# An attention kernel's direct path: four sink columns instead of 32, masks from constants, the sink bias in one tile

## The diff under test

The direct path holds for exactly four sinks now, and four sink columns stand where 32 stood: the keys are 128 + 5 x 132 = 788 columns, the scores of a tile 260 columns, the folded scores 132. The masks are made from the constant 4. The loaded limits are read by `limits()`, called behind the first two tiles' maxima, for the flag alone. The sink bias matmul is left in the second tile of each pair only. In the hunks left out, the key buffers are placed by `K_ROOM` instead of `4 * K_COLS` bytes, and the buffer of `bias_2` goes.

```diff
@@ -29,10 +29,11 @@
 CHUNK = 512
 NCHUNK = ROWS // CHUNK
 VT = CHUNK // P
-SINKS = 32
+SINKS = 4
 WIN = 2 * P
 STEP = P + SINKS
 K_COLS = P + (TILES - 1) * STEP
+K_ROOM = -(-4 * K_COLS // 32) * 32
 FOLD = P + SINKS
 FIRST_Q = (slice(0, 2 * P), slice(2 * P, SEQ))
 FIRST_K = (slice(0, P + STEP), slice(P + STEP, K_COLS))
...
@@ -753,30 +753,17 @@
             dve.tensor_scalar(tri_r[:, :], col[:, :], line[:, 0:1], None, ALU.is_le).then_inc(s_mask, 1)
             dve.tensor_scalar(tri_c[:, :], col[:, :], line[:, 0:1], None, ALU.is_ge).then_inc(s_mask, 1)
             dve.tensor_scalar(line[:, 1:2], line[:, 0:1], float(HD), float(-HD), ALU.is_ge, ALU.mult).then_inc(s_mask, 1)
+            dve.tensor_scalar(keep[:, :], col[:, :], float(SINKS), None, ALU.is_lt).then_inc(s_mask, 1)
             dve.wait_ge(s_mask, 3)
             dve.tensor_tensor(line[:, 2:3], line[:, 1:2], line[:, 0:1], ALU.add).then_inc(s_mask, 1)
             dve.wait_ge(s_mask, 4)
+            dve.tensor_tensor(keep[:, :], keep[:, :], tri_r[:, :], ALU.max).then_inc(s_mask, 1)
+            dve.wait_ge(s_mask, 5)
             dve.tensor_scalar(turned[:, :], col[:, :], line[:, 2:3], NEG, ALU.is_ge, ALU.mult).then_inc(s_mask, 1)
-
-            dve.wait_ge(s_lims, 32)
-            dve.tensor_copy(words[:, :], lims_i[:, :]).then_inc(s_lims, 1)
-            dve.wait_ge(s_lims, 33)
-            low, high = (words[:, :].rearrange("p (l w) -> p w l", w=2)[:, w, :] for w in range(2))
-            dve.scalar_tensor_tensor(lims[:, :], low, 0.0, high, ALU.is_lt, ALU.add).then_inc(s_lims, 1)
-            dve.wait_ge(s_lims, 34)
-            dve.scalar_tensor_tensor(lims[:, :], lims[:, :], 2.0 ** 32, low, ALU.mult, ALU.add).then_inc(s_lims, 1)
-            dve.wait_ge(s_lims, 35)
-            dve.tensor_scalar(keep[:, :], col[:, :], lims[:, 0:1], None, ALU.is_lt).then_inc(s_mask, 1)
-            dve.tensor_scalar(line[:, 3:4], line[:, 2:3], lims[:, 0:1], None, ALU.is_lt).then_inc(s_mask, 1)
             dve.wait_ge(s_mask, 6)
-            dve.tensor_tensor(keep[:, :], keep[:, :], tri_r[:, :], ALU.max).then_inc(s_mask, 1)
+            dve.tensor_scalar(bias_0[:, :], keep[:, :], NEG, -NEG, ALU.mult, ALU.add).then_inc(s_bias, 1)
             dve.wait_ge(s_mask, 7)
-            dve.tensor_scalar(bias_1[:, :], turned[:, :], line[:, 3:4], -NEG, ALU.mult, ALU.add).then_inc(s_bias, 1)
-            dve.wait_ge(s_mask, 8)
-            dve.tensor_scalar(bias_0[:, :], keep[:, :], NEG, -NEG, ALU.mult, ALU.add).then_inc(s_bias, 1)
-            dve.tensor_scalar(line[:, 3:4], line[:, 3:4], NEG, -NEG, ALU.mult, ALU.add).then_inc(s_mask, 1)
-            dve.wait_ge(s_mask, 9)
-            dve.tensor_scalar(bias_2[:, :], col[:, :], 0.0, line[:, 3:4], ALU.mult, ALU.add).then_inc(s_bias, 1)
+            dve.tensor_scalar(bias_1[:, :], turned[:, :], -NEG, None, ALU.add).then_inc(s_bias, 1)
 
             for part, (q_cols, k_cols) in enumerate(zip(FIRST_Q, FIRST_K)):
                 dve.wait_ge(s_first_hi, 2 * part + 1)
@@ -786,10 +773,20 @@
                 dve.tensor_tensor(k_lo[0][:, k_cols], k_raw[:, k_cols], k_hi[0][:, k_cols].bitcast(F32),
                                   ALU.subtract).then_inc(s_first_lo, 1)
 
-            dve.tensor_scalar(unfit[:, 0:1], lims[:, 1:2], float(P), None, ALU.not_equal).then_inc(s_general, 1)
-            dve.wait_ge(s_general, 1)
-            dve.scalar_tensor_tensor(general[:, :], lims[:, 0:1], float(SINKS), unfit[:, 0:1], ALU.is_gt,
-                                     ALU.max).then_inc(s_general, 1)
+            def limits():
+
+                dve.wait_ge(s_lims, 32)
+                dve.tensor_copy(words[:, :], lims_i[:, :]).then_inc(s_lims, 1)
+                dve.wait_ge(s_lims, 33)
+                low, high = (words[:, :].rearrange("p (l w) -> p w l", w=2)[:, w, :] for w in range(2))
+                dve.scalar_tensor_tensor(lims[:, :], low, 0.0, high, ALU.is_lt, ALU.add).then_inc(s_lims, 1)
+                dve.wait_ge(s_lims, 34)
+                dve.scalar_tensor_tensor(lims[:, :], lims[:, :], 2.0 ** 32, low, ALU.mult, ALU.add).then_inc(s_lims, 1)
+                dve.wait_ge(s_lims, 35)
+                dve.tensor_scalar(unfit[:, 0:1], lims[:, 1:2], float(P), None, ALU.not_equal).then_inc(s_general, 1)
+                dve.wait_ge(s_general, 1)
+                dve.scalar_tensor_tensor(general[:, :], lims[:, 0:1], float(SINKS), unfit[:, 0:1], ALU.not_equal,
+                                         ALU.max).then_inc(s_general, 1)
 
             def maxima(m, i):
 
@@ -868,6 +865,7 @@
 
             for i in range(2):
                 maxima(i, i)
+            limits()
             pair(0, 0, True, False)
             pair(0, 1, False, False)
             for n in range(1, PAIRS - 1):
@@ -1105,8 +1103,8 @@
                         rows = slice(h * HD, (h + 1) * HD)
                         if part == 0 and i == 0:
                             pe.matmul(s_ps[0][:, h, 0:P], ident_b[:, :], bias_0[:, :], start=False, stop=False)
-                        elif part == 0:
-                            pe.matmul(s_ps[i % 2][:, h, P:FOLD], (bias_1 if i == 1 else bias_2)[rows, :],
+                        elif part == 0 and i == 1:
+                            pe.matmul(s_ps[1][:, h, P:FOLD], bias_1[rows, :],
                                       ident_b[rows, h * HD:h * HD + SINKS], start=False, stop=False)
 
             def turn_probs(m, i):
@@ -1188,7 +1186,7 @@
             pe.wait_ge(s_ident, 2)
             pe.wait_ge(s_identb, 1)
             pe.wait_ge(s_clear, 1)
-            pe.wait_ge(s_bias, 3)
+            pe.wait_ge(s_bias, 2)
             for i in range(2):
                 scores(i, i, 0, 0)
             pair(0, 0, True, False)
```

More of the change, by code:

```diff
@@ L110, in attn_moe_gmlp @@
         k_raw = at("k_raw", o + 3072, [P, K_COLS], F32)
-        o += 3072 + 4 * K_COLS
+        o += 3072 + K_ROOM
         v_raw = [at(f"v_raw{b}", o + 3072 * b, [P, TILES, P], F32) for b in range(2)]
@@ L129, in attn_moe_gmlp @@
         bias_1 = at("bias_1", o + 256, [P, P], BF16)
-        bias_2 = at("bias_2", o + 512, [P, P], BF16)
-        o += 768
+        o += 512
         v_sink = [at(f"v_sink{b}", o + 512 * b, [P, P], F32) for b in range(2)]
@@ L135, in attn_moe_gmlp @@
         k_lo_1 = at("k_lo1", o, [P, K_COLS], F32R)
-        assert o + 4 * K_COLS <= stage_at, (o, stage_at)
+        assert o + K_ROOM <= stage_at, (o, stage_at)
         o = z_at + GT * DM * 4
@@ L142, in attn_moe_gmlp @@
         o += 12288
-        k_hi = [at(f"k_hi{b}", o + 4 * K_COLS * b, [P, K_COLS], F32R) for b in range(2)]
-        k_lo = [at("k_lo0", o + 8 * K_COLS, [P, K_COLS], F32R), k_lo_1]
-        assert o + 12 * K_COLS <= xt_at
+        k_hi = [at(f"k_hi{b}", o + K_ROOM * b, [P, K_COLS], F32R) for b in range(2)]
+        k_lo = [at("k_lo0", o + 2 * K_ROOM, [P, K_COLS], F32R), k_lo_1]
+        assert o + 3 * K_ROOM <= xt_at
         g_rel = at("g_rel", stage_at, [P, SEQ], F32)
```

## The computation

```python
# q, k, v: 2 x 8 heads x 768 x 64, float32
scores = scale * np.matmul(q, k.transpose(0, 1, 3, 2))
pos = np.arange(S)
is_sink = pos[None, :] < int(n_sink)
rel = pos[:, None] - pos[None, :]
in_window = (rel >= 0) & (rel < int(window))
scores = np.where(is_sink | in_window, scores, -1000000000.0)
a = np.exp(scores - np.max(scores, axis=-1, keepdims=True))
a = a / (np.sum(a, axis=-1, keepdims=True) + 1e-09)
x = np.matmul(a, v)        # then heads side by side, 1536 rows x 512
# first block: theta = x @ w_theta; zr, zi = x cos(theta), x sin(theta)
#   u = x + w_tok_r @ zr + w_tok_i @ zi;  x2 = u + relu(u @ w_ch)
# second block: h = relu(x2 @ w_in), halves u and v, v normalised and mixed by
#   w_spatial + b_spatial;  out = (u * v) @ w_out
```

## Baseline

| what | us |
|---|---|
| time, median of 3 runs | 457.25 (455.58 to 458.42) |
| the profiled execution, span | 454.5 |
| PE busy | 431.5 (95%) |
| PE weight loads busy | 368.7 (81%) |
| DVE, ACT, POOL busy | 227.4, 168.3, 189.4 |
| PE busy between 0 and 14 us | 3.04 |
| PE busy between 30 and 60 us | 29.20 |

### Profiler output for the unedited kernel

The page is one execution under the profiler, slowest core; times in us unless marked ns, Lnnn a source line. Parts: engine busy times, 40 slices in busy tenths (PEclk is TensorE's granted clock), DMA queues, the critical chain, the costliest instruction groups (busy, mean ns, idle before and its releaser), DMA issues.

```text
span 454.5 us, 7202 instructions
## 1 busy us (share of the span) xinstructions
PE 431.5 (95%) x2712; PEld 368.7 (81%) x2712; DVE 227.4 (50%) x470; ACT 168.3 (37%) x420; POOL 189.4 (42%) x130
## 2 busy tenths in 40 slices
PE   0999999999978999999999999999999999999997
PEld 0676777777656889999999997887887889999885
DVE  5557887777636997233322646516415303333222
ACT  2436656656623983233323104325213211111221
POOL 3399987892000038886664400000000174442442
PEclk9999999999997999999999999999999999999999
DMA  3743545421000002003100023000002000000222
GB/s 117 278 149 124 203 147 163 150 84 43 1 2 5 1 3 91 0 1 134 52 2 0 1 99 143 1 0 1 0 0 93 0 0 1 0 0 0 93 93 92
DMA packets 9443, 26.94 MB, mean 59 GB/s; under 512 B 1216, under 2 KB 2240, under 8 KB 9408
## 3 DMA queue, kind: packets, MB, share of 16 engines
q1 hardware_dynamic: 7776, 21.24, 13.3%
q0 software_dynamic: 1344, 5.24, 3.2%
q10 hardware_dynamic: 288, 0.00, 0.0%
HBM read 23.33 MB, written 3.15 MB: 58 GB/s over the span
## 4 chain that ended last, share of the span: by engine, by line
PE 85%; POOL 6%; DVE 3%; DMA 2%; ACT 2%; issue 1%; ACTq 0%; SPq 0%; DVEq 0%; POOLq 0%
PE ps L1082 23%; PE ps L1084 22%; PE ps L1083 22%; PE ps L1139 6%; PE ps L1100 5%; PE ps L1118 2%; PE ps L1152 1%; PE ps L1146 1%; DMA lims_i<-in_window 1%; DMA k_raw<-in_k_t 1%; POOL th_lo L454 1%; POOL k_lo L428 1%; POOL q_lo L430 1%; PE ps L1120 1%; DVE x2l L1003 0%
## 5 line engine op out<-in xcount | busy, mean ns | idle before, releaser
L1082 PE MATMUL ps<-tok_hi,zl 128*128 128x384 f32 x192 | 64.2, 335 | 0.2 <-POOL zl L471 0.2
L1083 PE MATMUL ps<-tok_lo,zh 128*128 128x384 f32 x192 | 64.1, 334 | 0.0
L1084 PE MATMUL ps<-tok_hi,zh 128*128 128x384 f32 x192 | 64.1, 334 | 0.0
L529 ACT ACTIVATE probs<-ps,neg_max 128x160 f32<-128x160 f32 (+1 forms) x96 | 37.1, 399 | 44.7 <-DVE neg_max L806 44.5
L471 POOL TENSOR_TENSOR zl<-cos_sb,zh 128x768 fp32r<-128x768 f32 x8 | 18.9, 2368 | 64.2 <-ACT zh L637 64.2
L977 DVE TENSOR_TENSOR x_t<-ps,x_t 128x768 f32<-128x768 f32 x16 | 15.3, 957 | 58.9 <-PE ps L1084 58.8
L503 POOL DMA_DIRECT2D wo_raw<-in_moe_w_out x1 | 0.8, 782 | 86.0 <-PE ps L1084 86.0
L1082 PEld LDWEIGHTS ps<-tok_hi,zl 128*128 128x128 f32 x192 | 36.0, 188 | 0.6 <-POOL zl L471 0.6
L1083 PEld LDWEIGHTS ps<-tok_lo,zh 128*128 128x128 f32 x192 | 36.0, 188 | 0.0
L1084 PEld LDWEIGHTS ps<-tok_hi,zh 128*128 128x128 f32 x192 | 36.0, 188 | 0.0
L498 POOL TENSOR_TENSOR vl<-vn_sb,vh 128x768 fp32r<-128x768 f32 x8 | 19.6, 2446 | 37.2 <-ACT vh L687 37.2
(11 more groups left out here) (150 smaller groups left out, 1138.9 us busy)
## 6 DMA issues: line engine op xcount, KB each, us to landing
tok_raw<-in_w_tok SPq DMA_DIRECT2D x6, 768.0 KB, 6.8
k_raw<-in_k_t SPq DMA_DIRECT2D x8, 464.0 KB, 5.4
q_raw<-in_q_t SPq DMA_DIRECT2D x8, 384.0 KB, 3.6
v_raw<-in_v_p SPq DMA_DIRECT2D x8, 384.0 KB, 3.0
out<-o_sb SPq DMA_DIRECT2D x12, 256.0 KB, 2.0
sp_raw<-in_w_sp SPq DMA_DIRECT2D x3, 768.0 KB, 6.0
in_raw<-in_moe_w_in POOLq DMA_DIRECT2D x1, 2048.0 KB, 8.4
th_raw<-in_moe_w_theta POOLq DMA_DIRECT2D x1, 1024.0 KB, 5.6
```

Source lines behind the costliest of these rows:

```text
L529: act.activation(probs[i % 2][:, cols, h], s_ps[i % 2][:, h, cols], ACT.Exp, bias=neg_max[:, i % 2, h:h + 1], accum_out=sums[:, i, h:h + 1 ...
L1082: pe.matmul(dst, w_lo, m_hi, start=first, stop=False)
L1083: pe.matmul(dst, w_hi, m_lo, start=False, stop=False)
L1084: return pe.matmul(dst, w_hi, m_hi, start=False, stop=last)
```

## On the chip

The kernel now needs 1.4% less time.

The changed kernel takes 450.79 us (median of 4, 450.45 to 452.14) where the kernel before, on the same chip, takes 457.84 (455.58 to 458.47). The ratio is 0.986, with a 95% interval of 0.983 to 0.989: 1.4% faster, about 6.4 us. The two profiled spans are 454.5 and 448.6 us, 5.9 apart.

A forecast was written before the change was run, and what follows sets the result against it. Bounds: VectorE's k_lo before the first score matmul, GpSimd's splits up to about 41.7 us, then TensorE. Savings 2.9 + 0.6 + 2.7 = 6.2 us; 457.25 - 6.2 = 451.0 us, range 448.0 to 454.2.

The forecast's parts named there:

- The last six pairs: TensorE's scores in the last six pairs: narrower matmuls and dropped biases save 0.45 us a pair, 2.7 us in all.
- the narrower score matmuls: TensorE's six score matmuls a tile: 260 columns for 288 take about 0.07 off 0.69 us, in five tiles of six.
- the bias: Sink bias matmul on TensorE: four tiles a pair lose its 0.03 us each.
- The start: Before the first score matmul: constant masks let VectorE begin q_lo at about 7.15 instead of 10.02 us, 2.9 us off the path.
- the shorter splits: Splits of k up to about 41.7 us: 788 columns for 928 save about 0.9 us, booked as 0.6.
- the chain through GpSimd: From the second pair's load through GpSimd's splits to about 41.7 us: it moves forward with the earlier start.
- the load that might land late: Second pair's load, issued earlier, meets the theta load and may land late; so 0.6 us booked instead of about 0.9.
- Behind attention: Everything after attention: unchanged, only moves earlier, no gain booked.
- The way to the other side: TensorE's slow stretches, at the start and behind attention, lengthen some 10 us; narrower matmuls give nothing: about 459 us.

## Looking back

### Why the prediction was right, and where its sum was not

The time was right, 451.0 forecast and 450.79 measured, and so was the direction. That the number came so near was partly luck: the sum had 2.25 us too much in front of the third pair and 1.9 too little behind it.

**The main cause.** The kernel is faster because TensorE, which is the chain through attention, has less to do in each tile's scores: from the third pair to the eighth a pair takes 12.79 instead of 13.45 us, which gave 3.9 of the 5.9 us between the two profiles. With the small bias matmul put back alone in tiles 2 to 5 a pair takes 13.15 us (67.45 to 80.60) and the kernel 453.73 us instead of 450.79, so the removed bias is 0.36 us a pair and the larger part, and the columns, 288 to 260, are the other 0.30. The reverse run agrees: with 288 columns kept and the bias alone left out a pair takes 13.09 us, again 0.36 less than before and 0.30 more than the changed kernel.

**The last six pairs, forecast 2.7 us.** Right in kind, too small: 3.9 measured. The forecast was 0.07 us a tile from the narrower score matmuls, in five tiles, and 0.03 from the bias, in four. The mis-sized term is the bias, booked at the 0.03 us that the chain showed on it. It costs 0.13 us a tile (six score matmuls take 0.68 us with it and 0.55 without). The chain put down to the bias only the time between its own start and its successor's; the score matmuls around it also ran wider apart, 0.20 instead of 0.12 us between the second and the third pair of them. The columns were booked at 0.35 us a pair and gave 0.30, of which the score matmuls show 0.04 in each of five tiles (0.72 before, 0.68 with the bias put back in the changed kernel). Of the bias's 4 x 0.13 us a pair 0.16 are given back: without it TensorE waits some 0.2 us once a pair in front of the product with V, seven times in all, and with it put back once.

**The start, forecast 2.9 us off the path.** The masks from constants were to let VectorE make the first low parts earlier, and the lead was booked in full. The first score matmul did start 2.82 us earlier, 8.14 for 10.96. The step that failed is that this lead stays. 1.25 us was left of it, with the shorter splits, at the third pair, where 2.9 + 0.6 = 3.5 had been forecast. The lead went in two places. VectorE's second q_lo (the low part of q's last 512 columns) now took 2.01 us beside GpSimd's v_d (a subtraction on V) instead of 0.68, so the second pair's load was issued 1.5 us earlier and not 2.9; and this k landed after 6.61 instead of 5.58 us. The load of the theta weights stood in front of it in both kernels, issued at 9.46 us, but k now followed 1.6 us behind it instead of 3.1; with k issued in front of it, it landed in 3.9. From there up to the third pair the chain is GpSimd's. With v_d held back, and the theta load with it, q_lo took 0.69 us, k was issued 1.5 us earlier and GpSimd started on it 4.17 us earlier, and the kernel took 447.47 us instead of 450.79; with GpSimd's split of the theta weights into high and low parts moved behind the third pair it took 448.03. The prediction had named the chain through GpSimd and the load that might land late, and booked the lead in full all the same, although the trace of the kernel before showed such a wait already: its mask operation on 128 x 128 elements took 1.56 us beside v_d and ended 0.09 us behind it, where the changed kernel's masks of that size, made before v_d, took 0.22 to 0.29. With the masks gone from there q_lo took their place. Only the shorter splits came as booked, 0.6 forecast and 0.8 measured (23.56 and 22.75 us from the landing of the second k to the third pair's scores).

How much the masks alone are worth is bounded, not settled: 1.3 us when only they were changed in the kernel before, 1.6 by the ratios when only they were put back in the changed kernel. That is less than the 2.9 forecast and more than the 0.44 by which the second k landed sooner. The last interval overlaps the changed kernel's. In the trace of the second case the third pair starts 2.17 us later, of which 0.7 is GpSimd's chain; in front of the rest stand an addition of VectorE that waited 4.3 us for GpSimd, and half-clock matmuls behind that. Where these fall differs from one kernel to the next, and no run held TensorE's clock at one level.

**Behind attention, forecast 0.** From the last turn of x to the end it was 0.7 us less (320.6 and 319.9 us), in a part that the change doesn't touch. After an idle stretch of 4 us in both kernels, TensorE ran at half clock: eight theta matmuls in a row followed each other every 0.43 us before, and five after; at full clock they come every 0.23. Three fewer make 0.6 us. Why there were fewer is not shown.

**The way to the other side**, longer slow stretches by some 10 us and narrower matmuls that give nothing, did not come. By the durations of its matmuls TensorE's half-clock stretch at the start ended at 20.0 us instead of 30.1, but a second one, from 24 to 30 us, followed a wait of 2.0 us for GpSimd.

**In short:** 2.25 us too much forecast for the part in front of the third pair, 1.2 too little for the six pairs, 0.7 too little for the rest.

### What to carry to other kernels

A lead at the start is worth what is left of it at the next point where two engines meet: follow the load and the helper engine's queue that the earlier start releases, before booking it. A small operation in the middle of a run of equal matmuls can cost more than the time that the chain puts down to it (0.13 us against 0.03 here); compare the spacing of its neighbours with and without it. An operation of VectorE that takes several times its usual time and ends with one of GpSimd's is a wait, and moving the GpSimd operation can be worth a good part of the change at hand: here one line, which held back v_d and with it the theta load, was worth 3.2 us, where the whole change had given 6.4.

### What the runs showed that was not expected

VectorE's addition on 128 x 6 elements took 0.16 to 4.33 us in these kernels. It took 0.16 or 0.17 us where GpSimd had nothing under way, and each time that it started during a GpSimd operation it ended 0.02 to 0.04 us behind one: at 35.14 beside 35.11 us in the changed kernel with the old mask operations put back, at 34.41 beside 34.38 in the changed kernel. This was so for every such addition in the eight profiles. The Trainium skill, page "SBUF — State Buffer", section "Who interferes with whom", says that some VectorE forms, `tensor_scalar` among them, can take a port pair that GpSimd shares, and that the one that comes second is blocked for the whole instruction. The traces agree for the addition, which is a `tensor_scalar` (4.33 us, started 0.22 us behind GpSimd's 4.52). The q_lo of 2.01 us, a `scalar_tensor_tensor`, ended 0.54 us behind v_d, which is most of the 0.69 that it took when v_d was held clear of it, so it seems to have stood still until v_d was over. With the masks alone changed and with the theta split moved it ended 0.54 to 0.55 us behind v_d as well.

In the profile of the changed kernel TensorE's granted clock reads so (stretch and its length in us, busy time and matmuls, clock, DMA share, GB/s):

```profile
18.00:20.00 2.00, 2.00 (x15) 1.00 0.89 368
20.00:22.00 2.00, 1.82 (x21) 1.00 0.01 3
22.00:24.00 2.00, 0.17 (x2) 0.87 0.00 0
24.00:26.00 2.00, 2.00 (x16) 0.50 0.48 135
26.00:28.00 2.00, 2.00 (x14) 0.50 1.05 385
...
30.00:32.00 2.00, 2.00 (x23) 0.92 0.04 13
```

Between 24 and 30 us it is at the lower of its two levels, 1.2 of 2.4 GHz, after a wait of 2.0 us for GpSimd, and gets through 14 to 16 matmuls in 2 us instead of 21 to 24. Before 20 us the column reads 1.00, but the same matmuls have the durations of the low level (0.58 us a pair of 260 columns, 0.39 later); the kernel before shows the same up to 30.1 us. For the start of an execution, the durations are to be trusted and not the column.
